# One program for the feed-forward and the soft mixture, a ring of nine expert units, transposes through four banks

## The edit

The second block is gone: each engine's part of the mixture becomes a function that it calls behind its part of the feed-forward, with waits on semaphores in place of the barrier. `web` has two slots, both over `wr`, so that the ring has nine; the unit for the last `wec` slot is issued when the feed-forward's first products are done, and the two over `wr` as its four slots are used up. The token tiles are transposed through four banks. `siT` is cleared behind the logits, `stack4` and `pick` are made in the first stage, and the output has a staging slot for each tile, over `wea`. Small tiles change places.

```
-    NRING = NEARLY + NCK + 1
+    NWEB = 2
+    NRING = NEARLY + NCK + NWEB
...
-        web = sb("web", [P, KD * F2])
+        web = sb("web", [P, NWEB, KD * F2])
...
-        ost = sb("ost", [P, 4, DM])
+        ost = wea[:, :, :].rearrange("p r n -> p (r n)")[:, 0:NTILE * DM].rearrange("p (i n) -> p i n", n=DM)
...
+        xtbank = [bank[7]] + bank[4:7]
+        NXB = len(xtbank)
+        def sync_moe(sp):
+            for L in range(NRING, len(EW)):
+                sp.wait_ge(ew_used, L - NRING + 1)
+                load_ew(sp, L)
...
+                sp.dma_start(out_v[c // 2, (c % 2) * TH + tt], ost[:, i_, :]).then_inc(out_sent, 16)
+            sp.wait_ge(out_sent, 16 * NTILE)
+        def tensor_moe(pe):
+            for t in range(NTILE):
+                if t == 0:
+                    pe.wait_ge(x2_act, TT // 2 * (NCK - 1))
+                    pe.wait_ge(x2_dve, TT // 2 * (NCK - 1))
+                elif t == (NCK - 1) * TT:
+                    pe.wait_ge(x2_act, TT // 2 * NCK)
+                    pe.wait_ge(x2_dve, TT // 2 * NCK)
+                if t >= NXB:
+                    pe.wait_ge(xt_dve if t % 2 else xt_act, (t - NXB) // 2 + 1)
+                for kd in range(KD):
+                    last = pe.transpose(xtbank[t % NXB][:, kd * P:(kd + 1) * P], x2[:, t, kd * P:(kd + 1) * P], ident[:, :])
+                last.then_inc(xt_ready, 1)
...
+        def scalar_moe(act):
+            for t in range(0, NTILE, 2):
+                act.wait_ge(xt_ready, t + 1)
+                c, tt = divmod(t, TH)
+                act.copy(xT[:, c, :, tt * P:(tt + 1) * P], xtbank[t % NXB][:, :].rearrange("p (k n) -> p k n", n=P)).then_inc(xt_act, 1)
...
+        def vector_moe(dve):
...
+            dve.wait_ge(lg_ready, 1)
+            dve.memset(siT[:, :, :, :], 0.0)
+            dve.wait_ge(lgT_set, 1)
...
# (in sync_ffn, behind its loop)
+            sp.wait_ge(h_ready, NU)
+            load_ew(sp, NEARLY + NCK - 1)
+            for b_ in range(NWEB):
+                sp.wait_ge(g_used, NU - WR + 2 * (b_ + 1))
+                load_ew(sp, NEARLY + NCK + b_)
+            sync_moe(sp)
# (in scalar_ffn, vector_ffn and tensor_ffn, at the end)
+            scalar_moe(act)
+            vector_moe(dve)
+            tensor_moe(pe)
...
# (in the first stage, on VectorE)
+                dve.wait_ge(ident_set, 1)
+                dve.tensor_reduce(stack4[:, :], ident[:, :].rearrange("p (j s) -> p s j", j=4), AX.X, ALU.add)
...
+                last.then_inc(consts_made, 1)
...
-        with nc.Block() as block:
-            H1 = [(bank[0], bank[1]), (bank[7], bank[2])]
-            @block.sync
-            def _(sp):
-                for L in range(NEARLY + NCK - 1, len(EW)):
-                    if L >= NRING:
-                        sp.wait_ge(ew_used, L - NRING + 1)
-                    load_ew(sp, L)
...
-                for t in range(NTILE):
-                    if t >= 2:
-                        pe.wait_ge(xt_taken, t - 1)
```

More of the change, by code:

```diff
@@ L78, in clustered_attention_rational_ffn_soft_moe @@
     NEARLY = 4
-    NRING = NEARLY + NCK + 1
-    GAP = 1120
+    NWEB = 2
+    NRING = NEARLY + NCK + NWEB
     ctx = ExitStack()
@@ L168, in clustered_attention_rational_ffn_soft_moe @@
         ffn.close()
+        lgT = sb("lgT", [P, HALF])
+        lgN = sb("lgN", [P, TH, NCH, SLOTS])
+        dsh = sb("dsh", [P, TH, NCH, SLOTS])
+        dex = sb("dex", [P, TH, NCH, SLOTS])
+        cfl = sb("cfl", [P, TH, NCH, SLOTS])
+        small = sb("small", [P, 64])
+        rowm = sb("rowm", [1, P])
+        rowx = sb("rowx", [1, SLOTS])
+        dsum = sb("dsum", [P, P])
+        rinv = sb("rinv", [P, 2, SLOTS])
         xts = ExitStack()
@@ L173, in clustered_attention_rational_ffn_soft_moe @@
         xts.close()
-        ost = sb("ost", [P, 4, DM])
[L175 to L178, removed]
         c3 = sb("c3", [P, TH, NCH, 3 * SLOTS], F32R)
         siT = sb("siT", [P, KD, E, 32])
+        sisb = sb("sisb", [P, DM])
+        s3 = sb("s3", [3 * SLOTS, DM], F32R)
+        cT = sb("cT", [3 * SLOTS, NTILE, P], F32R)
+        rest = sb("rest", [P, 1408])
+        cex = lgT[:, :].rearrange("p (t c s) -> p t c s", c=NCH, s=SLOTS)
+        ost = wea[:, :, :].rearrange("p r n -> p (r n)")[:, 0:NTILE * DM].rearrange("p (i n) -> p i n", n=DM)
         x2f = x[:, :, :].rearrange("p k n -> p (k n)")
@@ L232, in clustered_attention_rational_ffn_soft_moe @@
         ew_in = [sem(f"ew_in{i}") for i in range(NRING)]
-        (ew_used, xt_ready, xt_taken, lg_ready, lgT_set, pm_set, pmT_ready, rowx_set, lgN_ready, lgN_set, mxb_ready, dsh_set,
+        (ew_used, xt_ready, xt_act, xt_dve, lg_ready, lgT_set, pm_set, pmT_ready, rowx_set, lgN_ready, lgN_set, mxb_ready, dsh_set,
          dex_set, si_ready, si_set, dsum_set, den_ready, rinv_step, siT_ready, siT_set, h1_set, hT_ready, hT_set,
          so_set, sf_ready, s3_step, s3_set, c_step, cex_set, c3_set, cT_ready, cT_set, y_ready, y_act, y_dve) = (sem(x_) for x_ in (
-            "ew_used xt_ready xt_taken lg_ready lgT_set pm_set pmT_ready rowx_set lgN_ready lgN_set mxb_ready dsh_set "
+            "ew_used xt_ready xt_act xt_dve lg_ready lgT_set pm_set pmT_ready rowx_set lgN_ready lgN_set mxb_ready dsh_set "
             "dex_set si_ready si_set dsum_set den_ready rinv_step siT_ready siT_set h1_set hT_ready hT_set "
             "so_set sf_ready s3_step s3_set c_step cex_set c3_set cT_ready cT_set y_ready y_act y_dve").split())
-        out_sent = [sem(f"out_sent{i}") for i in range(4)]
+        out_sent = sem("out_sent")
+        consts_made = sem("consts_made")
         w_kept_dram = nc.dram_tensor("w_kept_dram", (FT, P, 2, 2, 512), F32).ap()
@@ L270, in ew_buf @@
                 return wec[:, b_ - NEARLY, :]
-            return web[:, :]
+            return web[:, b_ - NEARLY - NCK, :]
         def load_ew(sp, L, part=range(4)):
@@ L299, in steps @@
                 yield s, (s if s >= 0 else None), (s + 1 if 0 <= s + 1 < NP else None), (s + 2 if s + 2 < NP else None)
+        H1 = [(bank[0], bank[1]), (bank[7], bank[2])]
+        xtbank = [bank[7]] + bank[4:7]
[4 more added lines that the diff above has]
+                load_ew(sp, L)
+            out_v = out.rearrange("(b p t) n -> b t p n", b=B, p=P)
+            for i_ in range(NTILE):
+                tt, c = divmod(i_, NCH)
+                sp.wait_ge(y_dve if i_ % 2 else y_act, i_ // 2 + 1)
+                sp.dma_start(out_v[c // 2, (c % 2) * TH + tt], ost[:, i_, :]).then_inc(out_sent, 16)
+            sp.wait_ge(out_sent, 16 * NTILE)
@@ new lines, in tensor_moe, with combination_transposed, unit, turn @@
+        def tensor_moe(pe):
[11 more added lines that the diff above has]
+                last.then_inc(xt_ready, 1)
+            pe.wait_ge(xt_act, NTILE // 2)
+            pe.wait_ge(xt_dve, NTILE // 2)
+            pe.wait_ge(consts_made, 1)
+            pe.wait_ge(phi_in, 16)
+            for kd in range(KD):
+                for c in range(NCH):
+                    last = pe.matmul(bank[2][32 * c:32 * c + 32, 0:HALF], phi_sb[:, kd, :], xT[:, c, kd, :],
+                                     start=(kd == 0), stop=(kd == KD - 1))
+            last.then_inc(lg_ready, 1)
+            pe.wait_ge(lgT_set, 1)
+            for tt in range(TH):
+                last = pe.transpose(bank[4][:, tt * P:(tt + 1) * P], lgT[:, tt * P:(tt + 1) * P], ident[:, :])
+            last.then_inc(lgN_ready, 1)
+            pe.wait_ge(pm_set, 1)
+            pe.transpose(bank[3][0:1, 0:P], small[:, 0:1], ident[:, :]).then_inc(pmT_ready, 1)
+            pe.wait_ge(rowx_set, 1)
+            pe.matmul(bank[3][:, P:P + SLOTS], ones[0:1, :], rowx[:, :], start=True, stop=True).then_inc(mxb_ready, 1)
+            pe.wait_ge(dex_set, 1)
+            for tt in range(TH):
+                for c in range(NCH):
+                    pe.matmul(bank[5][32 * c:32 * c + 32, :], dex[:, tt, c, :], x2[:, c * TH + tt, :],
+                              start=(tt == 0), stop=(tt == TH - 1))
+            for tt in range(TH):
+                for c in range(NCH):
+                    last = pe.matmul(bank[6][32 * c:32 * c + 32, 0:P], dex[:, tt, c, :], ones[:, :],
+                                     start=(tt == 0), stop=(tt == TH - 1))
+            last.then_inc(si_ready, 1)
+            pe.wait_ge(dsum_set, 1)
+            pe.matmul(bank[3][:, 2 * P:2 * P + SLOTS], dsum[:, :], stack4[:, :], start=True, stop=True).then_inc(den_ready, 1)
+            pe.wait_ge(si_set, 1)
+            for kd in range(KD):
+                last = pe.matmul(bank[4][:, kd * SLOTS:(kd + 1) * SLOTS], sisb[:, kd * P:(kd + 1) * P], stack4[:, :],
+                                 start=True, stop=True)
+            last.then_inc(siT_ready, 1)
+            pe.wait_ge(siT_set, 1)
+            def combination_transposed():
+                pe.wait_ge(c3_set, 1)
+                for i_ in range(TH):
+                    if i_ >= 1:
+                        pe.wait_ge(cT_set, i_)
+                    for c in range(NCH):
```

(140 more changed lines are left out.)

200 lines of the change are left out of this document (removed).

## The program it belongs to

```
def _moe2_ref(x, phi, w1, w2):
    logits = x @ phi                                  # 1536 x 32
    d = np.exp(logits - logits.max(0, keepdims=True))
    d /= d.sum(0, keepdims=True) + 1e-09
    slot_input = (d.T @ x).reshape(E, S_per_e, D)
    for e in range(E):
        h = np.maximum(slot_input[e] @ w1[e], 0.0)    # w1[e] 512 x 1024
        slot_out[e] = h @ w2[e]                       # w2[e] 1024 x 512
    c = np.exp(logits - logits.max(1, keepdims=True))
    c /= c.sum(1, keepdims=True) + 1e-09
    return c @ slot_out.reshape(n_slots, D)
```

## The kernel as it stood

| | |
|---|---|
| time, median of 3 runs | 697.75 us (695.64 to 699.72) |
| the profiled execution's own time | 699.2 us |
| its span | 697.4 us |
| TensorE busy | 600.0 us (86%) |
| VectorE busy | 463.4 us (66%) |
| ScalarE busy | 353.5 us (51%) |
| mean granted TensorE clock | 0.986 |
| last product of the feed-forward ends | 607.2 us |
| transposes of the token tiles begin | 608.2 us |
| first matmul of the experts | 631.60 us |
| last expert load lands | 680.57 us |
| first output tile issued | 687.08 us |

### One profiled run, no edit

The page is one execution under the profiler, slowest core; times in us unless marked ns, Lnnn a source line. Parts: engine busy times, 40 slices in busy tenths (PEclk is TensorE's granted clock), DMA queues, the critical chain, the costliest instruction groups (busy, mean ns, idle before and its releaser), DMA issues. The chain is left out here.

```text
span 697.4 us, 8410 instructions
## 1 busy us (share of the span) xinstructions
PE 600.0 (86%) x2885; PEld 387.7 (56%) x2885; DVE 463.4 (66%) x778; ACT 353.5 (51%) x644; POOL 160.7 (23%) x106
## 2 busy tenths in 40 slices
PE   2485898989898989889899999999999998878754
PEld 1243544545454545444588887888888887633201
DVE  3364656566666666656799999999999997732103
ACT  4032565555555555456666666666566664421002
POOL 0021584757574747630000000000000000000000
PEclk9999999999999999999999999999999999999988
DMA  8996939394949192527077778665557654056994
GB/s 188 209 250 170 275 114 267 106 279 97 284 93 301 32 301 45 182 87 275 1 271 277 291 298 296 254 242 180 191 211 265 239 181 168 31 223 214 387 364 181
DMA packets 75882, 145.15 MB, mean 208 GB/s; under 512 B 31968, under 2 KB 42304, under 8 KB 69696
## 3 DMA queue, kind: packets, MB, share of 16 engines
q1 hardware_dynamic: 75840, 144.62, 64.9%
HBM read 101.81 MB, written 19.92 MB: 175 GB/s over the span
## 5 line engine op out<-in xcount | busy, mean ns | idle before, releaser
L974 DVE TENSOR_REDUCE pmax<-bank 128x1 f32<-128x384 f32 x192 | 105.0, 555 | 87.3 <-PE bank L716 87.1
L833 ACT ACTIVATE pr<-bank 128x384 f32<-128x384 f32 x192 | 89.8, 489 | 109.3 <-PE bank L739 107.5
L460 PE MATMUL bank<-xhl,wr 128*128 128x512 f32 x576 | 140.1, 393 | 1.9 <-DMA wr<-w_kept_dram 1.9
L460 PEld LDWEIGHTS bank<-xhl,wr 128*128 128x128 f32 x576 | 108.8, 189 | 25.9 <-DMA wr<-w_kept_dram 2.7
L473 PE MATMUL bank<-wr,gh 128*128 128x512 f32 x384 | 118.3, 390 | 0.0
L624 POOL TENSOR_TENSOR psm<-pr,psm 128x768 f32<-128x768 f32 x52 | 94.8, 1822 | 55.8 <-ACT pr L833 55.8
L739 PE MATMUL bank<-ops 128*128 128x384 f32 x384 | 103.1, 367 | 0.2 <-DMA ops<-mrow 0.2
L739 PEld LDWEIGHTS bank<-ops 128*128 128x128 f32 x384 | 64.2, 191 | 53.3 <-issue 44.9
L716 PE MATMUL bank<-ops 128*128 128x384 f32 x192 | 77.2, 411 | 16.0 <-DMA ops<-ohT 5.4
L753 PE MATMUL bank<-pr,vn 128*64 128x384 f32 x384 | 83.0, 511 | 3.9 <-ACT ou L839 3.9
L473 PEld LDWEIGHTS bank<-wr,gh 128*128 128x128 f32 x384 | 72.2, 188 | 14.8
(11 more groups left out here) (155 smaller groups left out, 641.7 us busy)
## 6 DMA issues: line engine op xcount, KB each, us to landing
wr<-w_kept_dram SPq DMA_DIRECT2D x48, 1024.0 KB, 4.8
w_kept_dram<-wsplit SPq DMA_DIRECT2D x32, 512.0 KB, 4.4
wea<-in_moe_w_dram SPq DMA_DIRECT2D x32, 512.0 KB, 6.0
wec<-in_moe_w_dram SPq DMA_DIRECT2D x24, 512.0 KB, 9.1
ops<-hi SPq DMA_DIRECT2D x48, 192.0 KB, 5.4
wraw<-in_moe_w_in_dram SPq DMA_DIRECT2D x16, 256.0 KB, 5.2
wraw<-in_moe_w_out_dram SPq DMA_DIRECT2D x16, 256.0 KB, 5.1
web<-in_moe_w_dram SPq DMA_DIRECT2D x8, 512.0 KB, 10.5
```

Source lines behind the costliest of these rows:

```text
L460: last = pe.matmul(hbank[n % HB][:, :], wr[:, n % WR, 0, w_, kd * P:(kd + 1) * P], xhl[:, c, x_, kd, :], start=(i_ == 0), stop=(i_ == len( ...
L833: act.activation(pr[:, n % PR, head, :], sbank[e % SR][:, 0:HALF], ACT.Exp, scale=SCALE).then_inc(exp_done, 1)
L974: dve.tensor_reduce(pmax[:, idx // 2, idx % 2:idx % 2 + 1], mbank[n % 2][:, 0:HALF], AX.X, ALU.max).then_inc(mx_taken, 1)
```

## On the chip

Run time went down by 1.3%.

The changed kernel takes 688.94 us (median of 5 runs, 687.56 to 692.30) against 697.37 us before (5 runs, 695.64 to 699.72): ratio 0.987, 95% interval 0.9836 to 0.9903. It is faster by 8.4 us.

A forecast was written before the change was run, and what follows sets the result against it. The prediction took the last 110 us as bound by the expert weights; 5.4 (drain) + 3.2 (earlier first slot) + 1.0 (output) = 9.6 us, from 697.75 to 688.1 us. It predicted 688.0 us, 8 in 10 between 684.5 and 691.5.

The forecast's parts named there:

- The drain: Expert loads waiting for a free slot: the ninth slot takes one unit out, 2.10 MB / 387 GB/s = 5.4 us.
- The start: Head of the mixture: first slot frees 3.2 us earlier, from transposes 3.6 us earlier and the siT fill's 0.4 us.
- the price of one transpose: Transposes after the feed-forward's last product: eight take 1.06 us, so 48 take 6.4 us; last copy 3.6 us earlier.
- The fill of siT: Head of the stage: the 0.91 us fill moves behind the logits, the lgT copy hides half, 0.4 us comes back.
- The output: Output tiles no longer wait for a slot (2.79 and 2.06 us), but 3.1 MB need 8.6 of 10 us: 1 us.
- The sum: Whole kernel: 5.4 + 3.2 + 1.0 = 9.6 us less, from 697.75 to 688.1 us.
- The way it could have ended slower: Three early loads delay the feed-forward's last products and transposes, say 15 us, giving 703 us; held unlikely, slower 0.02.

## Review

### Why the prediction was right

**The main cause.** The expert loads set the end, and two parts of the change act on that one chain. The ninth ring slot takes one of eight units out of the drain, that is, out of the loads that must wait for a free slot: 46.99 us from first issue to last landing before, 42.11 and 41.75 us in two profiles after. With the ninth slot alone undone the drain is 46.76 us and the kernel 5.2 us slower. The transposes through four banks start the drain earlier: the logits begin 6.07 us after the feed-forward's last product instead of 10.83. With the two banks and the copies in turn put back alone they begin at 9.29 us, and the kernel is 4.2 us slower. With both undone, and everything else of the change kept, it ran at 0.998 of the time before (0.9951 to 1.0009): all the rest of the change together came to 1.4 us by that ratio, and the interval reaches from 3.4 us faster to 0.6 us slower. The costs in time are against the first measurement of the changed kernel; against a second one, on another chip, they are 3.5 and 2.5 us.

**The drain, forecast at 5.4 us less.** It was 2.10 MB at 387 GB/s for the unit that moves into the idle stretch. The two profiles give 4.9 and 5.2 us less. The rate held: once steady, the slices of the drain after show 383 to 388 GB/s. The Trainium skill, "DMA: Bandwidth & Descriptors", gives about 358 GB/s as the HBM's limit for one core, in its section "Where 436 GB/s comes from", by which the unit would take 5.9 us, an estimate. The trace of this core, which ran alone, shows 387 GB/s and decides.

**The start, forecast 3.2 us earlier.** It was 3.6 us for the transposes less 0.4 for the fill of siT. Measured: 4.76 us up to the logits, 3.2 of them the four banks with the copies no longer in turn, and 1.55 the single program with the small VectorE work moved out of the head of the stage. The step that was mis-sized is the price of one transpose: 6.4 us for 48, scaled from eight that took 1.06 us at the head of a stage; in a row without gaps 48 take 5.40 us. The fill of siT, the tile of the slot inputs, did come back about as forecast. ScalarE's copy of the logits to lgT ends at 614.64 us, but the VectorE maximum that needs it waits for the 0.91 us fill, and TensorE's transpose of that maximum begins at 615.78: 1.14 us, against 0.64 before, so 0.5 us is lost.

**The output, forecast at 1 us less.** It gave 0.33 (11.47 to 11.14 us from the first output matmul to the end). The waits for a staging slot, 2.79 and 2.06 us on the chain before, are gone, and the end came hardly earlier: the twelve tiles, 3.1 MB, must be moved either way, at 366 GB/s in the slices before and 380 after, and from the first issue to the end it is 10.3 us before and 10.0 after.

**What the sum left out.** After the last load lands, TensorE has the last unit, the gathering and VectorE's two steps to do before the first output matmul. The forecast counted no change there. This took 5.36 us before and 8.08 and 6.79 us after, since TensorE came out of the drain's waits at the lower clock. Windows of the first profile of the changed kernel (us, TensorE busy (instructions), granted clock, DMA share, GB/s):

```profile
660.00:664.00 4.00, 1.92 (x16) 1.00 1.05 387
664.00:666.00 2.00, 0.00 (x0) 1.00 1.05 384
666.00:668.00 2.00, 1.98 (x16) 0.68 1.05 386
668.00:670.00 2.00, 1.04 (x8) 0.50 0.63 232
670.00:672.00 2.00, 0.68 (x4) 0.50 0.05 17
672.00:674.00 2.00, 2.00 (x16) 0.50 0.00 0
674.00:676.00 2.00, 2.00 (x10) 0.50 0.00 0
676.00:678.00 2.00, 1.86 (x4) 0.76 0.00 0
```

Busy 1.92 of 4 and then 0 of 2 us, TensorE falls from 1.00 to 0.50, that is from 2.4 to 1.2 GHz, and the last unit (3.64 us instead of 1.92) and the gathering (2.91 instead of 1.90) run there. With additional transposes in those waits both ran at 1.00, twice, and the stretch was 5.36 us. The Trainium skill, "TensorE: Matmul & The Clock Gate", Part 1, says that the throttled state is the default and that activity releases it; the trace agrees: granted 0.50 behind the waits, and 1.00 again from 677 us on, after TensorE had been busy without a gap from 671.32 us.

The lower clock is not new with the ninth slot. The kernel before met it in its drain too, but in other units; the last two:

```profile
675.30 3.49 PE L1149 MATMUL bank<-wec,x 128*32 128x512 f32 x16 [3.48 <-DMA wec<-in_moe_w_dram]
680.62 1.92 PE L1149 MATMUL bank<-web,x 128*32 128x512 f32 x16 [1.83 <-DMA web<-in_moe_w_dram]
```

Only the last unit counts for the end. In the three profiles with eight slots it ran at 1.00 and the stretch was 5.36, 5.36 and 5.35 us; in the three with nine slots and no additional work it was 8.08, 6.79 and 7.08. That nine slots must end so is not shown by three profiles.

**The sum.** Forecast 5.4 + 3.2 + 1.0 = 9.6 us; measured 8.4, and 7.3 us in a second measurement on another chip (ratio 0.9894, 0.9850 to 0.9938). By the second profile of the changed kernel: 4.76 - 0.30 up to the first expert matmul, 5.24 in the drain, -1.43 behind it, 0.29 in the output: 8.56 us. The first profile shows only 4.98 us (90.24 less 85.26), because another 2.9 us went to the lower clock: 1.6 in the first unit (3.58 against 1.98 us) and 1.3 behind the last; the other 0.7 us lies in the short steps before the first expert matmul and in the drain. So the time came out within 1 us of the forecast with the mechanism right and three sizes off. That it is so near is in part luck, since two of them cancel: the start gave about 1.3 us more than forecast, and the clock behind the drain, which the sum left out, took 1.4 us or more. The third, the output, gave 0.7 us less.

**The way it could have ended slower** was that the early loads delay the feed-forward's last products. They did not. The loads are issued from 595.4 us on, when the products of the feed-forward's first layer are done and the last reload of the weight ring has landed (nothing moves from 592 to 596 us). They then go at up to 412 GB/s beside the last twelve products of the second layer. Before and after the change these wait equally long for VectorE:

```profile
604.16 0.50 PE L473 MATMUL bank<-wr,gl 128*128 128x512 f32 x1 [1.39 <-DVE gl L423]
```
```profile
602.22 0.50 PE L707 MATMUL bank<-wr,gl 128*128 128x512 f32 x1 [1.39 <-DVE gl L656]
```

They end 3.00 us after this start before and 3.02 us after the change, and the 48 transposes behind them run without a gap.

### What to carry to other kernels

Where loads through a ring set the end, write the end as the time of the first free slot plus the loads that remain times one transfer: anything that frees the first slot earlier and anything that moves a load ahead of it then add up. Price the short chain behind the last landing at both levels of the TensorE clock, because it follows a wait (here 5.36 us at the higher, up to 8.08 where the lower one held), and count stages from a common event instead of comparing spans, since one late transfer or one stretch at the lower clock elsewhere is as large as a term of the sum.

### What the runs showed of the hardware

The same program met the lower clock in one run and not in another at the same place. In one profile of the changed kernel the first unit's matmuls took the stretch to the first free slot to 3.58 us; in the other it was 1.98 us. The windows of the first show the level there (us, TensorE busy (instructions), granted clock, DMA share, GB/s):

```profile
620.00:622.00 2.00, 2.00 (x12) 0.50 0.00 0
...
626.00:628.00 2.00, 2.00 (x12) 0.50 0.00 0
628.00:630.00 2.00, 2.00 (x20) 0.71 0.00 0
```

and those of the second:

```profile
618.00:622.00 4.00, 4.00 (x32) 0.67 0.00 0
622.00:626.00 4.00, 2.93 (x47) 1.00 0.02 4
626.00:630.00 4.00, 4.00 (x44) 1.00 0.42 136
```

Both come to these matmuls through the same chain of short steps between TensorE, VectorE and ScalarE. The kernel with the ring of eight had it too (3.37 us). So had one of the two profiles of the kernel with additional transposes in the drain, which come only much later (3.49 us); the other did not (1.99 us). What decides it between runs of one program stays open.
